# Places of rows in expert lists by a maximum over classes from PSUM, and the slot matrices' low halves made in two parts

## The chip, the cores and the metric

One core of a Trainium2 chip. Its engines run side by side, each with its own instruction stream, and meet only at semaphores: TensorE (PE) multiplies matrices into PSUM, VectorE (DVE) and ScalarE (ACT) work element by element, GpSimd (POOL) does small work and issues indirect DMAs, SyncE (SP) issues plain ones. PSUM has eight banks, written here as `ps[:, bank, column]`. The metric is the time of the whole program on the device in microseconds, the median of several executions.

## The reference

The input `x` is 4 x 3584 x 192. Three layers follow each other on its 14,336 rows:

```python
attn = causal_conv(x, softmax(weight))            # 8 heads, 7 taps
logits = attn @ phi                               # 32 slots = 8 experts x 4
d, c = softmax(logits, 0), softmax(logits, 1)
slot_in = d.T @ attn
slot_out[e] = relu(slot_in[e] @ w1[e]) @ w2[e]
x = c @ slot_out                                  # rows of the second layer
noisy = x @ w_gate + log1p(exp(x @ w_noise)) * noise
top2 = the two largest of the 8 in each row; g = softmax of the two
out[row] = sum over k of g[k] * (relu(x[row] @ t_w1[top2[k]]) @ t_w2[top2[k]])
```

So every row goes through exactly two of eight experts in the last layer.

## The kernel before, in words

A row lies at (p, t): partition p of 128, column t of 112. The program has four parts: the convolution and the first layer (0 to about 160 us), the choice of experts (to about 190), the sorting of rows into blocks of 128 rows (to about 245), and the expert passes over these blocks, most of the time. The change lies in the sorting.

Each row has one of 28 classes, one for each pair of experts. All rows of a class are to lie together, in blocks of 128. Each row's place is counted in this way:

- DVE makes the one-hot table `oh` (class x column, L1178, four parts). PE counts each class in each column by 28 one-column products (L1665), DVE casts these to `col16` (L1190), and a product with ones gives the whole count of each class in each partition (`sum_ps`, L1673).
- DVE works out blocks and first blocks of each class from the counts in `cnt` (L1192 to L1206): counts are shifted by 7 for whole blocks, two scans (L1199) add them up, the first block of each class goes to `first16` (L1201), and the last step releases `starts_ready`.
- PE adds up the place of every row for every class, in banks 0 to 6, four classes to a bank: a triangle of ones times the one-hots (rows of the class in lower partitions, L1669), 28 products that add the columns before (L1676), and the class starts times 128 (L1680, `rank_ps`).
- DVE multiplies each bank with the one-hots (L1211), so that only the own class is left, adds up the 28 classes in a tree (L1219 to L1223), casts, and splits the place into block (`pos_h[:, 0]`) and row in the block (`pos_h[:, 1]`).
- Beside this PE turns the class starts into columns (L1684, `starts_ps`); DVE copies them (`ctr`, L1214, and `cls_col[:, 6:8]`, L1215) and compares (`past`, L1216, L1217); PE finds from these where each block lies (L1691, L1692) and which expert it has (L1694); DVE adds a ramp and spreads it to `cell_of` (L1229).
- A loop of 14 groups of 8 columns (from L1242) makes one-hots of block and row on DVE, ACT scales one of them by the partition's number (L817), and PE adds up the table of rows from them (L1706). From the table POOL gathers rows (L632), from the array `pay` in memory, which holds each row's 32 centres `cg` and its two gates.

Two more pieces of work stand in the same stretch. The low halves of the slot matrices, `a_low(i)` (L1106, four, each reads one of banks 0 to 3, which the places then reuse, so PE waits for `a_lo` 4 before L1669), go by SP's copies (L522) to `a3`. The gates: DVE compares the two chosen experts (L1185, two compares), adds and takes a reciprocal (L1187, L1188); POOL multiplies and writes them into `cg` (L620 to L625), then SP writes `cg` to `pay` (L529).

The order on each engine is written out by hand. A `step(...)` on DVE or POOL waits until the instruction has ended before the next begins.

## Time and profile before

| | |
|---|---|
| median of 3 executions | 850.67 us (850.02 to 851.01) |
| the profiled execution's own time | 850.94 us |
| its span, first to last instruction | 849.2 us |
| PE busy | 789.8 us (93%) |
| DVE busy | 644.1 us (76%) |
| ACT busy | 479.6 us (56%) |
| POOL busy | 353.5 us (42%) |
| mean granted clock of PE | 0.956 of full speed |

The span is the time from the first to the last instruction of the core; the time of the execution has a little around it. Busy shares are means over the whole program. In a timeline each line is an instruction or a run of like ones, with its start from the span's beginning, how long it took, its engine, line, what it writes and reads, and in brackets how long the engine stood idle before it and what ended that. The granted clock is given as a share of 2.4 GHz: 0.50 is 1.2 GHz.

### The profile page before, as it was taken

The page shows a single profiled execution, that of the slowest core. Times are in us where ns is not written, and L with a number is a line of the kernel's source. Part 1 is how long each engine was busy: PE and PEld are TensorE (multiplying, and loading weights), DVE is VectorE, ACT ScalarE, POOL GpSimd, SP SyncE. Part 2 cuts the span into 40 slices and gives each one's busy share as a digit, 9 for nine tenths or more (in the row PEclk, how much of TensorE's full clock was granted, in tenths as well). Part 3 has the DMA queues.
Part 4 walks back from the last instruction along what each step waited for, and adds up shares of the span by engine and source line. Part 5 has one row for each costly group of instructions (what it writes and reads, how often), then busy time and mean ns, then how long its engine had stood idle before and what let it go on. Part 6 is the DMA issues. An engine that isn't in the chain of part 4 may idle for free. (4 is left out here: it accounts for less than half of the span.)

```text
span 849.2 us, 25473 instructions
## 1 busy us (share of the span) xinstructions
PE 789.8 (93%) x7465; PEld 582.5 (69%) x7466; DVE 644.1 (76%) x1642; ACT 479.6 (56%) x1057; POOL 353.5 (42%) x393
## 2 busy tenths in 40 slices
PE   4999988865969999999999999999999999999994
PEld 3555553724437888877777777777777777777773
DVE  6787775599958988877777777777777777777772
ACT  2566565141645555556666666666666666666662
POOL 6000001001032323335566566666665666666642
PEclk9999997775879999999999999999999999999998
DMA  8999979945022333333444444444454444444541
GB/s 239 260 299 329 340 199 261 266 109 170 1 61 78 84 87 97 88 108 104 116 105 114 115 107 111 112 110 111 107 116 115 107 111 109 114 107 111 117 109 21
DMA packets 98724, 115.21 MB, mean 136 GB/s; under 512 B 13088, under 2 KB 71824, under 8 KB 98544
## 3 DMA queue, kind: packets, MB, share of 16 engines
q1 hardware_dynamic: 80512, 97.59, 40.7%
q0 software_dynamic: 17536, 16.91, 12.0%
q8 instruction: 30, 0.49, 0.3%
q14 instruction: 22, 0.18, 0.1%
q10 hardware_dynamic: 624, 0.04, 0.0%
HBM read 39.74 MB, written 27.77 MB: 80 GB/s over the span
## 5 line engine op out<-in xcount | busy, mean ns | idle before, releaser
L1752 PE MATMUL ps<-w2hl,x_ring 128*128 x1848 | 339.3, 326 | 0.0
L829 ACT ACTIVATE x_ring<-ps 128x512 f16<-128x512 f32 x462 | 250.7, 595 | 108.2 <-PE ps L1731 105.3
L1374 DVE SCALAR_TENSOR_TENSOR x_ring<-ps,x_ring 128x512 f16<-128x512 f32 x462 | 297.2, 685 | 17.7 <-ACT x_ring L829 14.1
L632 POOL DMA_INDIRECT stage<-pay_rows,row_id x146 | 142.6, 977 | 256.8 <-PE ps L1731 190.0
L1752 PEld LDWEIGHTS ps<-w2hl,x_ring 128*128 128x128 f16 x1848 | 171.0, 98 | 90.9 <-issue 1.0
L646 POOL DMA_INDIRECT out_rows<-x_ring,row_out x146 | 182.5, 1250 | 58.3 <-issue 42.5
L1756 PE MATMUL ps<-w2hl,x_ring 128*128 x1848 | 190.9, 247 | 1.0 <-DVE x_ring L1374 1.0
L1756 PEld LDWEIGHTS ps<-w2hl,x_ring 128*128 128x128 f16 x1848 | 159.9, 98 | 31.5 <-DVE x_ring L1374 1.6
L1731 PE MATMUL ps<-c,x_ring 96*128 96x128 f16 x1848 | 142.5, 220 | 0.5 <-DVE c L1367 0.5
L835 ACT ACTIVATE x_ring<-ps,scl 128x192 f32<-128x192 f32 x146 | 61.3, 420 | 116.1 <-PE ps L1756 116.1
L1731 PEld LDWEIGHTS ps<-c,x_ring 96*128 96x128 f16 x1848 | 120.8, 98 | 1.0 <-issue 0.7
L1367 DVE COPY c<-ps 96x256 f16<-96x256 f16 (+1 forms) x146 | 37.9, 259 | 98.5 <-PE ps L1721 98.0
L1384 DVE SCALAR_TENSOR_TENSOR x_ring<-ps,scl,x_ring 128x192 f32<-128x192 f32 x146 | 60.4, 413 | 15.9 <-ACT x_ring L835 14.0
L846 ACT ACTIVATE stage<-stage 128x64 f16<-128x64 f32 x170 | 49.7, 347 | 8.6 <-DMA stage<-pay_rows,row_id 8.6
L617 POOL TENSOR_TENSOR cg<-cg,rst 128x256 f32<-128x256 f32 x14 | 10.1, 722 | 106.1 <-DVE rst L962 106.1
L1721 PE MATMUL ps<-ident,stage 128*96 128x128 f16 x231 | 37.3, 221 | 6.0 <-DVE stage L1392 6.0
L1447 PE MATMUL ps<-x_ring,cv_room 128*128 128x384 f32 x104 | 41.7, 499 | 0.0
L1392 DVE SCALAR_TENSOR_TENSOR stage<-stage 128x32 f16<-128x32 f32 x170 | 34.5, 244 | 3.8 <-ACT stage L846 3.8
L817 ACT ACTIVATE stage<-gate_room,pidx 128x1112 f16<-128x1112 f16 x14 | 17.1, 1224 | 29.3 <-DVE gate_room L1242 29.3
L1706 PE MATMUL ps<-stage 128*128 128x278 f16 x112 | 28.3, 431 | 5.7 <-ACT stage L817 5.7
L692 ACT ACTIVATE w2hl<-ps,w_st 128x384 f32<-128x384 f32 x28 | 14.7, 576 | 29.0 <-PE ps L1459 29.0
L1473 PEld LDWEIGHTS ps<-ident,w2hl 128*96 128x96 f32 x224 | 23.8, 126 | 7.4 <-issue 6.5
(352 smaller groups left out, 703.8 us busy)
## 6 DMA issues: line engine op xcount, KB each, us to landing
x_ring<-a_room SPq DMA_DIRECT2D x231, 192.0 KB
out_rows<-zero SPq DMA_DIRECT2D x14, 768.0 KB, 8.6
stage<-in_moe_w SPq DMA_DIRECT2D x13, 768.0 KB, 8.3
x_ring<-in_x SPq DMA_DIRECT2D x6, 1536.0 KB, 12.2
a_room<-in_moe_w SPq DMA_DIRECT2D x8, 768.0 KB, 10.1
x_ring<-in_moe_w SPq DMA_DIRECT2D x5, 768.0 KB, 12.4
stage<-pay_rows,row_id POOLq DMA_INDIRECT x146, 2.8
out_rows<-x_ring,row_out POOLq DMA_INDIRECT x146, 2.3
```

Of the source, the lines that this page charges most:

```text
L632: g.indirect_dma_start(crow[:, n % CR, :], None, pay[:, :], bass.IndirectOffsetOnAxis(ap=row_id[:, n:n + 1], axis=0)).then_inc(g_in[n % CR ...
L646: g.indirect_dma_start(out[:, :], bass.IndirectOffsetOnAxis(ap=row_out[:, n:n + 1], axis=0), y[:, n % 4, :], None, **added).then_inc(y_out ...
L829: a.activation(hh[:, m % 2, 4 * half:4 * half + 4, :].rearrange("p j q -> p (j q)"), ps[:, 2 + 2 * (m % 2) + half, :], ACT.Relu).then_inc( ...
L835: a.activation(y_lo[:, b % 2, :], ps[:, 6 + b % 2, D:2 * D], ACT.Copy, scale=sc(SC_UN)).then_inc(ylo_ready, 1)
L846: last = a.activation(csp[:, b % 4, k, 0:2, :], crow[:, b % CR, 0:NS].unsqueeze(1).to_broadcast([P, 2, NS]), ACT.Copy, scale=gate)
L1367: v.tensor_copy(c3[:, b % 2, 0:n, :].rearrange("p k q -> p (k q)"), ps[0:KS, 0, 0:n * P // 2].bitcast(F16)).then_inc(c3_ready, 1)
L1374: last = v.scalar_tensor_tensor(hl[:, m % 2, 4 * half:4 * half + 4, :].rearrange("p j q -> p (j q)"), ps[:, 2 + 2 * (m % 2) + half, :], 0. ...
L1384: v.scalar_tensor_tensor(y[:, b % 4, :], ps[:, 6 + b % 2, 0:D], sc(SC_UN), y_lo[:, b % 2, :], ALU.mult, ALU.add).then_inc(y_ready, 1)
L1447: t_.matmul(ps[:, cv_bank(r, g), 0:COLS], toep[:, h, :], x_ring[:, s % 2, :, h * GRP:(h + 1) * GRP], start=True, stop=False, skip_group_ch ...
L1731: mm = t_.matmul(ps[:, 2 + 2 * (m % 2) + j // 4, (j % 4) * P:(j % 4 + 1) * P], a3_blk[:, m % 4, j * P:(j + 1) * P], c3[:, b % 2, k, :], st ...
L1752: t_.matmul(ps[:, 6 + b % 2, 0:2 * D], hh[:, m % 2, j, :], w, start=k == 0 and j == 0, stop=False)
L1756: mm = t_.matmul(ps[:, 6 + b % 2, 0:D], hl[:, m % 2, j, :], w, start=False, stop=final and j == FJ - 1)
```

## The change

The triangle gets 32768 on its diagonal (`tri_own`, made by POOL in its preamble), so that in PSUM the own class of a row holds its place plus 32768 and every other class a number below it. DVE takes the maximum over the classes by two reductions straight from PSUM, banks 4, 5, 6 and then banks 0 to 3, takes the larger of the two, and masks the 32768 away. Products, tree and cast go.

PE works the banks in the order 4, 5, 6, 0, 1, 2, 3: two triangles stand before the sum, three behind it, and banks 2 and 3 come as a last part, after the last low half. DVE makes two of the four low halves before the counts and two behind the class starts; the compare of the experts, the gates' reciprocal and the other count steps are put behind them. The copies of starts and sums and the cell table go from DVE to ACT; the ramp is added on PE by one more product; the second compare becomes `1 - first` on POOL. The experts' products stand before the cells' on PE.

```diff
@@ -35,6 +35,7 @@
...
 BIG = 3e38
+OWN = 32768.0
 CODES = [s - 64.0 for s in (0, 1, 3, 7, 12, 20, 30, 44)]
@@ -76,6 +77,7 @@
...
     T2_ORDER = (4, 5, 6, 7, 2, 3, 0, 1)
+    RANK_BANKS = (4, 5, 6, 0, 1, 2, 3)
     MAX_AT = {0: 0, 1: 1, 2: 2, 4: 3, 8: 4, 9: 5, 10: 6, 11: 7}
...
@@ -133,6 +135,7 @@
...
         tri16 = sb("tri16", [P, P], F16)
+        tri_own = sb("tri_own", [P, P], F16)
         ones16 = sb("ones16", [P, P], F16)
...
@@ -209,7 +212,6 @@
...
         oh = gl[:, :, :].rearrange("p t e -> p (t e)").bitcast(F16)[:, 0:NCL * T].rearrange("p (c t) -> p c t", t=T)
-        rank = gates[:, 0:NCL * T].rearrange("p (c t) -> p c t", t=T)
         hot1 = gates[:, 0:NB * HG].bitcast(F16).rearrange("p (s h b t) -> p s h b t", s=2, h=2, t=HH)
...
@@ -595,6 +597,8 @@
...
             step(g.tensor_copy(tri16[:, :], tri[:, :]))
+            step(g.tensor_scalar(tri_own[:, :], ident16[:, :], OWN, None, ALU.mult))
+            step(g.tensor_tensor(tri_own[:, :], tri_own[:, :], tri16[:, :], ALU.add))
             step(g.memset(ones16[:, :], 1.0))
...
@@ -617,6 +621,7 @@
...
             pool.wait_ge(gate_inv, 1)
+            step(g.tensor_scalar(pr[:, 6, :], pr[:, 5, :], -1.0, 1.0, ALU.mult, ALU.add))
             step(g.tensor_scalar(gm[:, 0, :], gm[:, 3, :], C_SCALE, None, ALU.mult))
...
@@ -810,6 +815,13 @@
...
             a.activation(gm[:, 2, :], gm[:, 2, :], ACT.Exp).then_inc(m_exp, 1)
+            act.wait_ge(starts_ps, 1)
+            a.activation(cls_col[:, 6:8], ps[0:NCL, 7, 454:456], ACT.Copy).then_inc(sums_ready, 1)
+            a.activation(ctr[:, :, :], ps[0:NCL, 7, 450:454].unsqueeze(2).to_broadcast([NCL, 4, P]), ACT.Copy
+                         ).then_inc(m_exp, 1)
+            act.wait_ge(cell_ps, 1)
+            a.activation(cell_of[:, :, :], ps[:, 7, 64:64 + FP + LC].unsqueeze(2).to_broadcast([P, FP + LC, HH]), ACT.Copy
+                         ).then_inc(m_exp, 1)
...
@@ -1179,55 +1191,53 @@
...
                     v.tensor_tensor(gm[:, 2, :], gm[:, 1, :], gm[:, 0, :], ALU.subtract).then_inc(m_diff, 1)
-            for i in range(E // 2):
-                a_low(i)
-            for k in range(2):
-                step(v.tensor_tensor(pr[:, 5 + k, :], pick[:, k, :], pick[:, 1 - k, :], ALU.is_lt))
-            dve.wait_ge(m_exp, 1)
-            step(v.tensor_scalar(gm[:, 3, :], gm[:, 2, :], 1.0, EPS, ALU.add, ALU.add))
-            v.reciprocal(gm[:, 3, :], gm[:, 3, :]).then_inc(gate_inv, 1)
+            a_low(0)
+            a_low(1)
             dve.wait_ge(col_ps, 1)
...
             dve.wait_ge(sum_ps, 1)
-            step(v.tensor_copy(cnt[:, 2, :], ps[:, 7, NS:NS + NCL]))
             cnt_i = cnt[:, 18:20, :].bitcast(I32)
-            step(v.tensor_scalar(cnt[:, 3, :], cnt[:, 2, :], P - 1.0, None, ALU.add))
-            step(v.tensor_copy(cnt_i, cnt[:, 2:4, :]))
+            sums = ps[:, 7, NS:NS + NCL]
+            step(v.tensor_scalar(cnt_i[:, 1, :], sums, P - 1.0, None, ALU.add))
+            step(v.tensor_copy(cnt_i[:, 0, :], sums))
             step(v.tensor_scalar(cnt_i, cnt_i, 7, None, ALU.arith_shift_right))
             step(v.tensor_copy(cnt[:, 4:6, :], cnt_i))
-            for r in range(2):
+            for r in (1, 0):
                 step(v.tensor_tensor_scan(cnt[:, 6 + r, :], ones[:, 0:NCL], cnt[:, 4 + r, :], 0.0, ALU.mult, ALU.add))
+                if r == 1:
+                    v.tensor_tensor(first16[:, :], cnt[0:1, 7, :], cnt[0:1, 5, :], ALU.subtract).then_inc(first_ready, 1)
+            a_low(2)
+            a_low(3)
+            step(v.tensor_copy(cnt[:, 2, :], sums))
             step(v.tensor_tensor(cnt[:, 8:10, :], cnt[:, 6:8, :], cnt[:, 4:6, :], ALU.subtract))
-            v.tensor_copy(first16[:, :], cnt[0:1, 9, :]).then_inc(first_ready, 1)
             step(v.tensor_scalar(cnt[:, 10:12, :], cnt[:, 6:10:2, :], float(FP), None, ALU.min))
...
                                    ).then_inc(starts_ready, 1)
-
-            for k in range(NCL // 4):
-                dve.wait_ge(rank_ps, k + 1)
-                v.tensor_tensor(rank[:, 4 * k:4 * k + 4, :], ps[:, k, 0:4 * T].rearrange("p (c t) -> p c t", c=4),
-                                oh[:, 4 * k:4 * k + 4, :], ALU.mult).then_inc(rank_used, 1)
-            dve.wait_ge(starts_ps, 1)
-            step(v.tensor_copy(ctr[:, :, :], ps[0:NCL, 7, 450:454].unsqueeze(2).to_broadcast([NCL, 4, P])))
-            v.tensor_copy(cls_col[:, 6:8], ps[0:NCL, 7, 454:456]).then_inc(sums_ready, 1)
+            step(v.tensor_tensor(pr[:, 5, :], pick[:, 0, :], pick[:, 1, :], ALU.is_lt))
+            dve.wait_ge(m_exp, 1)
+            step(v.tensor_scalar(gm[:, 3, :], gm[:, 2, :], 1.0, EPS, ALU.add, ALU.add))
+            v.reciprocal(gm[:, 3, :], gm[:, 3, :]).then_inc(gate_inv, 1)
+
+            def top_rank(part, lo, n):
+
+                v.tensor_reduce(pr[:, 1 + part, :], ps[:, lo:lo + n, 0:4 * T].rearrange("p k (c t) -> p t k c", c=4),
+                                AX.XY, ALU.max).then_inc(rank_used, 1)
+            dve.wait_ge(rank_ps, 3)
+            top_rank(0, 4, 3)
+            dve.wait_ge(m_exp, 2)
             v.tensor_scalar(past[:, 0:FP], col_iota[0:NCL, 0:FP], ctr[:, 0, 0:1], None, ALU.is_ge).then_inc(past_ready, 1)
             v.tensor_scalar(past[:, FP:], col_iota[0:NCL, FP:], ctr[:, 1, 0:1], None, ALU.is_ge).then_inc(past_ready, 1)
-            dve.wait_ge(rank_used, NCL // 4)
-            step(v.tensor_tensor(rank[:, 0:14, :], rank[:, 0:14, :], rank[:, 14:28, :], ALU.add))
-            step(v.tensor_tensor(rank[:, 0:7, :], rank[:, 0:7, :], rank[:, 7:14, :], ALU.add))
-            step(v.tensor_tensor(rank[:, 0:3, :], rank[:, 0:3, :], rank[:, 3:6, :], ALU.add))
-            step(v.tensor_tensor(rank[:, 0:2, :], rank[:, 0:2, :], rank[:, 2:7:4, :], ALU.add))
-            step(v.tensor_tensor(pos_f, rank[:, 0, :], rank[:, 1, :], ALU.add))
-            step(v.tensor_copy(pos_i[:, 0, :], pos_f))
+            dve.wait_ge(rank_ps, NCL // 4)
+            top_rank(1, 0, 4)
+            dve.wait_ge(rank_used, 2)
+            step(v.tensor_tensor(pos_i[:, 0, :], pr[:, 1, :], pr[:, 2, :], ALU.max))
             step(v.tensor_scalar(pos_i[:, 1, :], pos_i[:, 0, :], P - 1, None, ALU.bitwise_and))
-            step(v.tensor_scalar(pos_i[:, 0, :], pos_i[:, 0, :], 7, None, ALU.arith_shift_right))
+            step(v.tensor_scalar(pos_i[:, 0, :], pos_i[:, 0, :], 7, int(OWN) // P - 1, ALU.arith_shift_right,
+                                 ALU.bitwise_and))
             step(v.tensor_copy(pos_h[:, :, :], pos_i[:, :, :]))
-            dve.wait_ge(cell_ps, 1)
-            step(v.tensor_tensor(cell_of[:, :, :], ps[:, 7, 64:64 + FP + LC].unsqueeze(2).to_broadcast([P, FP + LC, HH]),
-                                 col_iota[:, :].unsqueeze(2).to_broadcast([P, FP + LC, HH]), ALU.add))
...
@@ -1238,6 +1248,8 @@
...
                     return iota_g[:, 0:n, :].unsqueeze(1).to_broadcast([P, 2, n, HH])
+                if isinstance(g, int) and g == 0:
+                    dve.wait_ge(m_exp, 3)
                 wait(dve, hot_p, g - 1)
...
@@ -1253,7 +1265,7 @@
...
             eid_s = eid[:, 2 * PRE:].rearrange("p (s x) -> p s x", x=3)
-            dve.wait_ge(sums_ps, 1)
+            dve.wait_ge(cell_ps, 1)
             step(v.tensor_copy(cls_col[:, 8:12], ps[0:NCL, 7, 444:448]))
...
@@ -1664,37 +1676,58 @@
...
             mm.then_inc(col_ps, 1)
-            pe.wait_ge(a_lo, E // 2)
-            for k in range(NCL // 4):
-                t_.matmul(ps[:, k, 0:4 * T], tri16[:, :], oh[:, 4 * k:4 * k + 4, :].rearrange("p c t -> p (c t)"),
+            def places(k):
+
+                t_.matmul(ps[:, k, 0:4 * T], tri_own[:, :], oh[:, 4 * k:4 * k + 4, :].rearrange("p c t -> p (c t)"),
                           start=True, stop=False, skip_group_check=True)
-                if k == 1:
-                    pe.wait_ge(col_ready, 1)
-                    t_.matmul(ps[:, 7, NS:NS + NCL], ones16[0:T, :], col16[:, :], start=True, stop=True
-                              ).then_inc(sum_ps, 1)
-            for c in range(NCL):
-                t_.matmul(ps[:, c // 4, c % 4 * T:(c % 4 + 1) * T], col16[:, c:c + 1].to_broadcast([T, P]),
-                          tri16[0:T, 0:T], start=False, stop=False, skip_group_check=True)
-            pe.wait_ge(first_ready, 1)
-            for k in range(NCL // 4):
+
+            def columns_before(k):
+
+                for c in range(4 * k, 4 * k + 4):
+                    t_.matmul(ps[:, k, c % 4 * T:(c % 4 + 1) * T], col16[:, c:c + 1].to_broadcast([T, P]),
+                              tri16[0:T, 0:T], start=False, stop=False, skip_group_check=True)
+
+            def class_starts(k):
+
                 t_.matmul(ps[:, k, 0:4 * T], row128[:, :], first16[:, 4 * k:4 * k + 4].unsqueeze(2).to_broadcast([1, 4, T]),
                           start=False, stop=True, skip_group_check=True).then_inc(rank_ps, 1)
+            now, late = RANK_BANKS[:5], RANK_BANKS[5:]
+            for k in now[:2]:
+                places(k)
+            pe.wait_ge(col_ready, 1)
+            t_.matmul(ps[:, 7, NS:NS + NCL], ones16[0:T, :], col16[:, :], start=True, stop=True).then_inc(sum_ps, 1)
+            pe.wait_ge(a_lo, 2)
+            for k in now[2:]:
+                places(k)
+            for k in now:
+                columns_before(k)
+            pe.wait_ge(first_ready, 1)
+            for k in now:
+                class_starts(k)
+            pe.wait_ge(a_lo, E // 2)
+            for k in late:
+                places(k)
+                columns_before(k)
+                class_starts(k)
             pe.wait_ge(starts_ready, 1)
...
             pe.wait_ge(sums_ready, 1)
+            pe.wait_ge(m_exp, 2)
             for j, mat in enumerate((0, 1, 3, 4)):
...
             pe.wait_ge(past_ready, 2)
-            t_.matmul(ps[:, 7, 64:64 + FP], ctr[:, 2, :], past[:, 0:FP], start=True, stop=True)
-            t_.matmul(ps[:, 7, 64 + FP:64 + FP + LC], ctr[:, 3, :], past[:, FP:], start=True, stop=True)
             for k, step_k in enumerate((4, 3)):
-                mm = t_.matmul(ps[0:1, 7, 208 + k * FP:208 + (k + 1) * FP], cls_col[:, step_k:step_k + 1], past[:, 0:FP],
-                               start=True, stop=True)
-            mm.then_inc(cell_ps, 1)
-            pe.wait_ge(rank_used, NCL // 4)
+                t_.matmul(ps[0:1, 7, 208 + k * FP:208 + (k + 1) * FP], cls_col[:, step_k:step_k + 1], past[:, 0:FP],
+                          start=True, stop=True)
+            t_.matmul(ps[:, 7, 64:64 + FP + LC], ones[0:1, 0:P], col_iota[0:1, :], start=True, stop=False,
+                      skip_group_check=True)
+            t_.matmul(ps[:, 7, 64:64 + FP], ctr[:, 2, :], past[:, 0:FP], start=False, stop=False, skip_group_check=True)
+            t_.matmul(ps[:, 7, 64 + FP:64 + FP + LC], ctr[:, 3, :], past[:, FP:], start=False, stop=True,
+                      skip_group_check=True).then_inc(cell_ps, 1)
+            pe.wait_ge(rank_used, 2)
             t_.matmul(ps[:, 6, 0:2 * NB], base_row[:, 0:P], base_row[:, P:], start=True, stop=True,
...
```

## Rows read from the trace of the kernel before

**Rows 1.** Stretches: length, busy time of each engine (instructions), granted clock, DMA share, GB/s.

```profile
192.07:212.22 20.15, 11.29 (x87) 7.51 (x86) 18.50 (x45) 1.56 (x2) 3.63 (x8) 0.58 0.59 179
196.51:200.70 4.19, 4.17 (x31) 3.07 (x32) 3.56 (x13) 0.00 (x0) 3.63 (x8) 0.50 0.89 201
200.70:203.00 2.30, 2.29 (x25) 1.25 (x22) 1.80 (x5) 0.00 (x0) 0.00 (x0) 0.96 0.88 202
212.22:240.05 27.83, 25.69 (x103) 12.15 (x104) 27.57 (x43) 17.14 (x14) 0.00 (x0) 0.90 0.00 1
```

**Rows 2.** DVE timeline: start, us, line, out<-in, idle before and what ended it.

```profile
192.07 2.72 DVE L1106 SCALAR_TENSOR_TENSOR x_ring<-ps,sk,x_ring 128x512 f16<-128x512 f32 x4
...
195.57 0.85 DVE L1188 RECIPROCAL gm<-gm 128x112 f32<-128x112 f32 x1
...
196.77 0.19 DVE L1192 COPY cnt<-ps 128x28 f32<-128x28 f32 x1 [0.30 <-PE ps L1673]
...
197.84 0.29 DVE L1197 CAST cnt<-cnt 128x56 f32<-128x56 int32 x1
198.17 0.54 DVE L1199 TENSOR_TENSOR_SCAN cnt<-ones,cnt 128x28 f32<-128x28 f32 x2
198.75 0.47 DVE L1200 TENSOR_TENSOR cnt<-cnt 128x56 f32<-128x56 f32 x1
...
201.45 3.81 DVE L1211 TENSOR_TENSOR gate_room<-ps,gate_room 128x448 f32<-128x448 f32 x7 [0.47 <-PE ps L1680]
...
206.29 1.77 DVE L1219 TENSOR_TENSOR gate_room<-gate_room 128x1568 f32<-128x1568 f32 x1
...
210.07 0.28 DVE L1223 TENSOR_TENSOR wins<-gate_room 128x112 f32<-128x112 f32 x1
...
211.45 0.73 DVE L1229 TENSOR_TENSOR cell_of<-ps,col_iota 128x556 f16<-128x556 f32 x1
212.22 0.74 DVE L1242 TENSOR_TENSOR gate_room<-cell_of,wins 128x1112 f16<-128x1112 f16 x1
```

**Rows 3.** PE timeline, matmuls, of the same stretch.

```profile
190.69 2.74 PE L1665 MATMUL ps<-ones,gate_room 128*112 128x1 f16 x28 [4.04 <-DVE gate_room L1178]
...
196.53 0.21 PE L1673 MATMUL ps<-col,ones 112*128 112x28 f16 x1 [0.74 <-DVE col L1190]
196.57 2.03 PE L1669 MATMUL ps<-gate_room,tri 128*128 128x448 f16 x5
198.39 2.73 PE L1676 MATMUL ps<-tri,col 112*128 112x112 f16 x28
201.06 1.50 PE L1680 MATMUL ps<-first,row 1*128 1x448 f16 x7
202.48 0.50 PE L1684 MATMUL ps<-ident,cnt 128*28 128x1 f32 x12
...
206.54 0.72 PE L1691 MATMUL ps<-halo,stage 28*128 28x85 f32 x2
...
207.57 0.72 PE L1694 MATMUL ps<-halo,cls_col 28*1 28x85 f32 x4
```

**Rows 4.** DVE reductions by line and form: total us, mean ns, idle before.

```profile
L923 DVE TENSOR_REDUCE w2m<-a_room 128x1 f32<-128x1536 f32 x4 | 7.0, 1742 | 0.0
...
L1007 DVE TENSOR_REDUCE nm_min<-ps 128x32 f32<-128x128 f32 x1 | 0.3, 291 | 0.7 <-PE ps L1566 0.7
```

**Rows 5.** ACT timeline: the first scaling of the table loop.

```profile
213.00 1.22 ACT L817 ACTIVATE stage<-gate_room,pidx 128x1112 f16<-128x1112 f16 x1 [19.36 <-DVE gate_room L1242]
```

**Rows 6.** POOL timeline: the first work behind its preamble, and the first gather.

```profile
36.66 0.62 POOL L617 TENSOR_TENSOR cg<-cg,rst 128x256 f32<-128x256 f32 x1 [18.24 <-DVE rst L962]
...
244.60 1.20 POOL L632 DMA_INDIRECT stage<-pay_rows,row_id  x1 [43.90 <-DVE row_out L1272]
```

**Rows 7.** SP timeline: issue of the write of centres and gates to memory.

```profile
203.52 0.38 SPq L529 DMA_DIRECT2D pay_rows<-cg  x1
```

**Rows 8.** DMA issues of 190 to 260 us: size, median us to landing.

```profile
pay_rows<-cg SPq DMA_DIRECT2D x1, 1904.0 KB, 6.1
```

## The prediction

> **What bounds the kernel now.** I read the stretches first. From 192.07 (the first low half of a slot matrix) to 212.22 us (the first one-hot compare of the table loop) DVE is busy 18.50 of 20.15 us, while PE has 11.29, ACT 1.56 and POOL 3.63; in the loop behind it, 212.22 to 240.05, DVE is busy 27.57 of 27.83 [rows 1]. So in both DVE sets the pace, and the second does not care when it begins. Everything that the change moves lies in the first.
>
> In the DVE timeline [rows 2] the reader is to see one unbroken chain: four low halves, the class counts, seven products of rank and one-hot (3.81), an adding tree that runs from 206.29 to the last sum at 210.07 (3.78), five steps to the halves of the positions (210.07 to 211.45) and the cell table (0.73). Its only two waits inside are 0.30 (for the column sums) and 0.47 (for the first rank bank). PE's timeline [rows 3] explains both: it waits for DVE, works from 196.57 on without a gap, and hands over the first finished bank just after DVE is through with the counts. What shortens DVE's chain here therefore moves everything behind it, until PE or ACT is late.
>
> **The change part by part**, walked from 192.07, where the one-hots end and which nothing in the change touches. Times are of the profiled execution.
>
> *To the sums.* DVE now makes two low halves, 2 x 0.68 (four take 2.72), to 193.43, and then the cast of the column counts, about 0.15. PE's 28 column products end at 190.69 + 2.74 = 193.43; behind them two triangle products now stand ahead of the sum. Five of those begin at 196.57 and the next kind at 198.39, so 0.365 each: 194.16, and 0.21 for the sum gives 194.37 [rows 3]. DVE starts on it at 194.40, having waited about 0.8 where it waited 0.30 before.
>
> *Counts up to the class starts.* Add, copy, shift at 0.22 each (the copy from PSUM at 196.77 is followed 0.22 later by the next), the cast back 0.33 (197.84 to 198.17), one scan 0.29 (half of 198.17 to 198.75), a subtraction 0.22: 1.50, so the starts stand at 195.90 [rows 2].
>
> *What is put behind them.* The other scan 0.29, two low halves 1.36: 197.55. Then seven small steps (copy, difference, minimum, three differences, starts). The trace had six of them and a cast in 2.23 (198.75 to 0.47 before 201.45); at 0.22 each seven are 1.54. I take 1.65, near the low end, because POOL no longer works beside them: DVE's difference at 198.75 took 0.47 for 56 elements, the sum at 210.07 0.28 for 112, and POOL was busy at the first and idle at the second [rows 1, 2]. 199.20. One compare (0.31; the second goes to POOL), the add 0.25 and the reciprocal 0.85: 200.61.
>
> *The maxima in place of products and tree.* The trace shows no reduction that crosses PSUM banks. It shows one of 1536 adjoining elements at 1.742 us and one of 128 taken from PSUM with a stride of 32 at 0.291 [rows 4]: 1.03 ns an element and 0.16 fixed, the strided one on the same line. So 3 banks (1,344 elements) 1.54 and 4 banks (1,792) 2.01. Below that nothing points: a maximum has to read every element, and no row here reads one in less. Above it I bound by PSUM's dearest row, the product at 3.81 / 7 = 0.54 a bank, which is 1.2 ns an element, or by a second pass for each element, 2.06 ns: +0.5 to +3.2 in all. I take the line of the two rows, since both are the same operation.
> With 0.03 between instructions the first ends at 202.18; two small compares 0.44, 202.62; the second maximum, 204.66. Four steps remain of the five between 210.07 and 211.45, 0.276 each, 1.10: 205.76. The products, the tree, the cast and the cell table are gone from DVE, and so are the copies of starts and sums.
>
> *POOL beside them.* POOL's gate work starts at the reciprocal, now 200.61 and not 196.51, and has nine operations for eight (4.19 x 9/8 = 4.7): it ends near 205.3, beside the maxima and the first of the four steps. A stretch like that of the 56-element difference costs 0.2; that nothing stretches is possible too. I add 0.2: first compare at 205.96.
> The Trainium skill, "SBUF — State Buffer", section "Who interferes with whom", says that a DVE reduction never contends with GpSimd on this chip, while a DVE operation with both inputs in SBUF does contend with a GpSimd one that reads. By that, the 4.7 us are moved from under differences to under reductions, and only the last maximum of two rows could be caught; the sum would stay as it is or be 0.2 less. The stretched difference above agrees with its second half; no row before has a reduction beside POOL.
>
> *Costs set at nothing.* New waits: ACT waits for the start products and the cell products, and behind it stands only the loop's first scaling, which needs DVE's first compare anyway; PE waits for ACT's copies, and behind it stand the cell products and the first lookup. ACT takes over the copies of sums and starts and the cell table. It is idle for 19.36 us before the loop's first scaling, which takes 1.22 for 1,112 elements [rows 5]; by that 512 cost about 0.6 and 556 about 0.65. PE: the three first banks. After the sum 3 x 0.365, 20 small products (28 from 198.39 to 201.06, 0.095 each) 1.91, three class starts of the same width 1.10: 198.5, and DVE asks at 200.61. Slack 2.1. The two late banks and the start products come next and are the thin cover: see the first rival. The cell products follow the compares (202.62): 1.75 as from 206.54 to 208.29 and one more pair, at most 0.72, then ACT 0.65 and two handovers 0.1: 205.85, level with DVE's own 205.76 to 205.96. So I cost the move at nothing with no slack at all. The two operations added to POOL's preamble cost some 0.8 there, in front of an idle time of 18.24 [rows 6].
> SP: its copies of the slot matrices wait for the last low half, 2.8 later; the write of the gates to memory waits for POOL, 4.6 later, so its issue slips from 203.52 to at most 208.1 [rows 7] and lands 6.1 later [rows 8], at 214.2. The first gather needs it. It ran at 244.60, released by DVE's last table row [rows 6], and would run near 238. Slack 24.
>
> **Sum.** 212.22 - 205.96 = 6.26 us. Loop, table, gathers and expert passes follow as they are. The profiled execution took 850.94 (span 849.2 and 1.74 around it): 844.7. The median shown is 0.27 below that execution, so I predict 844.4.
>
> **The rivals.**
> *PE's clock leaves the late banks late.* PE runs at half clock (0.50, 1.2 GHz) from 196.51 to 200.70 and at 0.96 in the next stretch, having worked back to back since 196.57 [rows 1, 3]. In the new order it works back to back from 190.69, so the rise should come earlier, by some 3 to 6 us. If it came only at 202, two late banks take 2 x (0.365 + 4 x 0.095 + 0.365) = 2.2 from 199.2 on, the twelve start products up to 1.1 (0.50 at full clock), ACT's two copies 0.9: 203.4 where DVE stands ready at 202.18. The compares and the second maximum then wait 1.2, the cells too: gain 5.1, 845.6. At full clock (0.21 a class start) the late banks need 1.2 and all is there at 201.9. For it: the 0.50 in the rows. Against: PE's work is now denser and earlier.
> *The maxima are dearer.* Crossing banks or the order (rows first, classes within) could cost. At 2.06 ns an element +3.2: gain 3.0, 847.6. For it: no row shows such a pattern. Against: the stride of 32 cost nothing.
> *Slower.* The same place decides: 3,136 elements are read alone on DVE's chain, in front of everything. The gain of 6.26 is used up where an element costs 1.03 + 6.26 / 3.136 = 3.0 ns; from 3.6 ns on the kernel is slower by more than 0.2%, and at 4.1 (four passes) it is 844.4 + 3.07 x 3.136 = 854.0. Against: the dearest reading of PSUM in the rows is 1.2.
> *The gain is hidden.* If a later step hung on the gates' write or on the copies of the slot matrices, the time would stay at 850.7. It would need the 24 us of slack to be gone.
>
> **How the numbers follow.** The forecast 0.64, clock 0.16, dearer maxima 0.13, hidden 0.04, slower 0.03. The forecast's own range: without POOL's stretch, with 1.54 for the seven steps and a clock that rises before the sum (0.3) it is 0.6 lower, and the three runs shown spread by 0.5 to either side: 843.2 to 845.2. The clock's case lies at 845.6; dear maxima by the 1.2 ns of the product add 0.5, and half of their case lies below 846.6. So 843.1 to 846.8 leaves out about 2 in 10. Faster by over 0.2% (1.7 us, about what a measurement of this kernel can tell from no change) is every case but the last two and a corner of the dear maxima: 0.93; same 0.04, slower 0.03.
>
> **What would show it.** The first compare of the loop near 206 and no adding tree; two DVE reductions of 1.5 and 2.0 us from PSUM; a wait of about 0.8 before the counts and none before the first maximum; PE's clock at full before 201; ACT's cell copy ending within 0.3 of the last position step; the gates' write landing long before the first gather. Wrong it would be if a reduction took over 2.5, or if DVE stood before the compares with the class starts or the loop for more than 1 us.

## The result and the profile after

The changed kernel takes 845.76 us (843.75 to 846.79), the kernel before 850.84 in the same runs: a ratio of 0.9937 (95% interval 0.9928 to 0.9947), faster by about 5.1 us. The profiled execution took 845.18 with a span of 843.3, against 850.94 and 849.2.

The stretches of the changed kernel come first: from the first low half to the first one-hot compare, the two stretches of clock that answer to [rows 1], and the table loop. The columns are those of [rows 1].

```profile
192.16:206.82 14.66, 13.26 (x89) 8.21 (x88) 11.54 (x32) 2.82 (x5) 3.74 (x9) 0.50 0.49 113
196.51:200.70 4.19, 4.19 (x21) 1.81 (x19) 3.92 (x13) 0.00 (x0) 0.48 (x2) 0.50 0.42 95
200.70:203.00 2.30, 1.91 (x18) 1.07 (x16) 0.76 (x1) 0.35 (x2) 1.98 (x5) 0.50 0.88 203
206.82:234.65 27.83, 25.70 (x103) 12.25 (x104) 27.58 (x43) 17.11 (x14) 0.00 (x0) 0.85 0.17 70
```

The stretch shrank from 20.15 to 14.66 us, by 5.49, while the loop kept its 27.83 to the hundredth. Of the 14.66 DVE is busy 11.54, so it now stands idle for 3.1 where it did for 1.65. And PE, busy for 13.26, has a granted clock of 0.50 in all three stretches up to the loop; in the kernel before it was 0.96 from 200.70 to 203.00 [rows 1].

DVE's timeline of the changed kernel, answering to [rows 2]:

```profile
192.16 1.40 DVE L1118 SCALAR_TENSOR_TENSOR x_ring<-ps,sk,x_ring 128x512 f16<-128x512 f32 x2
...
194.35 0.19 DVE L1201 TENSOR_SCALAR cnt<-ps 128x28 int32<-128x28 f32 x1 [0.61 <-PE ps L1698]
...
195.50 0.18 DVE L1208 TENSOR_TENSOR first<-cnt 1x28 f16<-1x28 f32 x1
...
195.83 1.41 DVE L1118 SCALAR_TENSOR_TENSOR x_ring<-ps,sk,x_ring 128x512 f16<-128x512 f32 x2
...
197.37 0.22 DVE L1212 TENSOR_TENSOR cnt<-cnt 128x56 f32<-128x56 f32 x1
...
199.20 0.85 DVE L1222 RECIPROCAL gm<-gm 128x112 f32<-128x112 f32 x1
199.97 1.49 DVE L1226 TENSOR_REDUCE wins<-ps 128x112 f32<-128x1344 f32 x1
203.32 0.25 DVE L1231 TENSOR_SCALAR halo<-col_iota,stage 28x85 f32<-28x85 f32 x1 [1.86 <-ACT stage L820]
...
203.66 2.00 DVE L1226 TENSOR_REDUCE wins<-ps 128x112 f32<-128x1792 f32 x1
205.69 0.28 DVE L1236 TENSOR_TENSOR wins<-wins 128x112 int32<-128x112 f32 x1
...
206.82 0.74 DVE L1254 TENSOR_TENSOR gate_room<-cell_of,wins 128x1112 f16<-128x1112 f16 x1
```

The products (3.81) and the tree (3.78) are gone; in their place stand two reductions of 1.49 and 2.00. Between them lies what the sum did not have: 1.86 us of waiting for ACT. Who keeps ACT is seen on PE, answering to [rows 3], and in ACT's own timeline:

```profile
190.78 2.75 PE L1677 MATMUL ps<-ones,gate_room 128*112 128x1 f16 x28 [3.74 <-DVE gate_room L1190]
...
197.24 2.04 PE L1692 MATMUL ps<-first,row 1*128 1x448 f16 x5
...
200.55 0.55 PE L1681 MATMUL ps<-gate_room,tri_own 128*128 128x448 f16 x1
...
201.89 0.72 PE L1714 MATMUL ps<-ident,cnt 128*28 128x1 f32 x12
...
205.43 0.58 PE L1728 MATMUL ps<-halo,stage 28*128 28x54 f32 x2
```

```profile
202.65 0.16 ACT L819 ACTIVATE cls_col<-ps 28x2 f32<-28x2 f32 x1 [8.92 <-PE ps L1714]
202.71 0.57 ACT L820 ACTIVATE stage<-ps 28x512 f32<-28x512 f32 x1
206.05 0.63 ACT L823 ACTIVATE cell_of<-ps 128x556 f16<-128x556 f32 x1 [2.76 <-PE ps L1728]
```

PE goes from 190.78 to 202.6 without a gap and has the start products at 201.89, behind both late banks; ACT's copies follow at once, and DVE's compares at 203.32. Each class start takes 0.4 here, at half clock (five in 2.04); at full clock it took 0.21 (seven in 1.50 in [rows 3]).

POOL and SP, answering to [rows 6] and [rows 7], show what was costed at nothing:

```profile
200.14 0.28 POOL L624 TENSOR_SCALAR wins<-wins 128x112 f32<-128x112 f32 x1 [65.12 <-DVE gm L1222]
...
204.09 0.43 POOL L630 TENSOR_TENSOR cg<-wins 128x112 f32<-128x112 f32 x1
239.20 1.20 POOL L637 DMA_INDIRECT stage<-pay_rows,row_id  x1 [34.68 <-DVE row_out L1284]
```

```profile
205.95 0.36 SPq L531 DMA_DIRECT2D pay_rows<-cg  x1
```

The gates end at 204.5 and their write is issued at 205.95; the first gather, at 239.20, is released by DVE's last table row as before (34.68 <-DVE), not by that write.

### The profile page after: what moved, and what is told of

It reads as the page before. It is cut to its first block and busy times, and to the rows that moved or that the text cites. A ratio compares the mean times of both kernels' runs of the same rounds, so it can differ in the third digit from the quotient of the medians.

```text
span 843.3 us, 25471 instructions
## 1 busy us (share of the span) xinstructions
PE 790.8 (94%) x7467; PEld 583.1 (69%) x7468; DVE 637.3 (76%) x1628; ACT 480.8 (57%) x1060; POOL 354.7 (42%) x396
## 5 line engine op out<-in xcount | busy, mean ns | idle before, releaser
L916 DVE TENSOR_SCALAR w2hl<-ps,w_st 128x384 f32<-128x384 f32 x28 | 16.6, 615 | 16.3 <-PE ps L1471 16.0
```

## The experiments

Two lengths are read from each profile: the way, from the start of the first low half to the first one-hot compare (20.15 before, 14.66 in the changed kernel), and the wait before the compares. Several expectations count from PE's first count product instead, which in most versions begins about 1.4 us earlier (21.53 before, 16.04 in the changed kernel). What lies behind the way does not move with it: span less first compare is 637.0 before, 636.5 in the changed kernel, and 635.7 to 637.0 in all the experiments. The start of the way itself varies from profile to profile (191.62 to 192.85 in the versions without idle products), which is one source of the spread between executions.

**The changed kernel again.**

> The changed kernel itself once more, on the same chip as the others of this call, for a second profile. Theory A (one-row products in the middle of PE's work keep its clock at half in this stretch): again 0.50 from 190.7 to past 205, a wait of 1.5 to 2.0 us before the compares, 15.8 to 16.3 us from the first count product to the first compare of the loop (16.04 in its first profile; 21.53 in the kernel before, 14.47 with full rows), time 845 to 846.5. Theory B (chance): the clock rises somewhere between 196 and 204 this time, the wait is under 1.0 and the way 14.5 to 15.5.

845.07 us (843.74 to 846.14), 0.9941 (0.9927 to 0.9954). This profile of the same program goes another way; three of its stretches (columns as above), then its DVE timeline:

```profile
193.40:196.00 2.60, 2.60 (x16) 1.44 (x16) 1.79 (x10) 0.36 (x2) 0.00 (x0) 0.50 0.00 0
196.80:197.05 0.25, 0.25 (x7) 0.16 (x5) 0.25 (x1) 0.00 (x0) 0.00 (x0) 1.00 0.00 0
197.50:200.50 3.00, 2.67 (x28) 1.34 (x26) 2.76 (x10) 0.30 (x2) 0.29 (x1) 0.94 0.52 118
```

```profile
201.75 2.00 DVE L1226 TENSOR_REDUCE wins<-ps 128x112 f32<-128x1792 f32 x1
203.78 0.45 DVE L1236 TENSOR_TENSOR wins<-wins 128x112 int32<-128x112 f32 x1
204.27 0.41 DVE L1237 TENSOR_SCALAR wins<-wins 128x112 int32<-128x112 int32 x1
...
205.28 0.74 DVE L1254 TENSOR_TENSOR gate_room<-cell_of,wins 128x1112 f16<-128x1112 f16 x1
```

The clock rises near 196.7 (a mean of 0.94 from 197.50 to 200.50; in the first profile it is 0.50 there), no wait stands before the compares, the way is 13.07, and the execution took 843.74, the fastest of its five. So theory B is right of this profile, though the median lies where theory A had it: the kernel runs with and without the rise, and the two profiles differ by 1.59 us in the way and 1.44 in the time. The other executions may divide in the same way: of the eleven of both runs three lie at 843.7 to 844.2 and eight at 845.0 to 846.8.

The rise came before the first class start, which begins at 197.05 here:

```profile
197.05 1.12 PE L1692 MATMUL ps<-first,row 1*128 1x448 f16 x5
```

In the first profile the clock was still at 0.50 when they began, at 197.24, and it stayed there up to 215.0. Up to the first class start PE does the same products in both; why the clock rose ahead of it in one and not in the other, these runs do not show.

**Class starts with full rows.** The product that adds a class's start is one row deep (128 times the start). Ones over 128 partitions times equal copies of the start give the same sum.

```diff
-first16 = sb("first16", [1, NCL], F16)
+first16 = sb("first16", [P, NCL], F16)
...
-v.tensor_tensor(first16[:, :], cnt[0:1, 7, :], cnt[0:1, 5, :], ALU.subtract)
+v.tensor_tensor(first16[:, :], cnt[:, 7, :], cnt[:, 5, :], ALU.subtract)
...
-t_.matmul(ps[:, k, 0:4 * T], row128[:, :], first16[:, 4 * k:4 * k + 4].unsqueeze(2).to_broadcast([1, 4, T]),
+t_.matmul(ps[:, k, 0:4 * T], ones16[:, :], first16[:, 4 * k:4 * k + 4].unsqueeze(2).to_broadcast([P, 4, T]),
```

> The changed kernel with the class starts as products of 128 rows (ones times 128 equal copies of the starts) and not of one row (128 times the starts); widths, order and results are the same. In the changed kernel's trace PE's clock stayed at 0.50 from 190 to 214 us though PE was busy for 12.1 of the 12.9 us up to 205, while in the kernel before it rose at 200.9. Theory A: the one-row products, which now stand in the middle of PE's work, do not lift the clock; with full rows the clock rises between 198 and 205, DVE's wait of 1.86 us before the compares falls below 1.0, the first one-hot compare comes at 205.5 to 206.3 (206.82 in the changed kernel), time 844.2 to 845.3. Theory B: the rows are no matter, the clock rises when it happens to; it stays at 0.50 to the loop, the wait stays 1.7 to 2.0 and the time 845 to 846.5.

843.63 us (842.77 to 844.15), 0.9920 (0.9907 to 0.9934). Two of these stretches and DVE's timeline of this version:

```profile
193.40:196.00 2.60, 2.60 (x20) 1.79 (x19) 1.99 (x9) 0.00 (x0) 0.00 (x0) 0.50 0.00 0
197.50:200.50 3.00, 2.18 (x33) 1.43 (x31) 2.84 (x7) 0.64 (x2) 0.77 (x2) 1.00 0.69 157
```

```profile
201.16 2.00 DVE L1226 TENSOR_REDUCE wins<-ps 128x112 f32<-128x1792 f32 x1
...
204.70 0.74 DVE L1254 TENSOR_TENSOR gate_room<-cell_of,wins 128x1112 f16<-128x1112 f16 x1
```

The clock is up, the wait gone, the way 13.08, and the time is below what theory A had. Since the changed kernel can do that too, it was taken once more:

> The version with class starts of 128 rows once more, for a second profile and on the same chip as the others of this call. Theory A (full rows let the clock rise whenever the chip next looks): the clock is at 1.0 by 200.5 again, DVE's wait before the compares 0.6 or less, way 13.0 to 13.7, time 843.0 to 844.2. Theory B (the first profile had luck, as the changed kernel's second one had): 0.50 to past 203 and a way near 14.7.

843.67 (843.51 to 844.25), 0.9920 (0.9905 to 0.9935): clock 1.0 from 197.50 to 200.50, way 13.08, theory A by its numbers. But this clock had risen at 196.4, before the first class start at 196.94, so the second profile says nothing about the rows of the class starts. What does is a clock still at half when the class starts begin. With full rows there are four such profiles (the first one here and three below, none with idle products); they began at 196.55, 197.61, 198.04 and 196.74, and the clock rose at 197.1, 199.0, 198.5 and 197.2. With one row there are three (the first of the changed kernel, and two versions below, one with the start products earlier and one with the low halves together), and in none of them did it rise before the loop. The times agree: 842.8 to 844.3 in nine executions with full rows, 843.7 to 846.8 in eleven of the changed kernel.

**A stream of idle products ahead of the counts**, 128 rows deep and, in a second kernel, one row deep; it changes no result.

```diff
+def warm(n):
+    for _ in range(n):
+        t_.matmul(ps[:, 4, 0:4 * T], tri16[:, :], c_all[:, 0:4, :]...)      # first kernel: 128 rows
+        t_.matmul(ps[:, 4, 0:4 * T], row128[:, :], c_all[0:1, 0:4, :]...)   # second kernel, in its place: one row
...
+pe.wait_ge(codes_ready, E + NCL)
+warm(20)
 pe.wait_ge(part_max, E + 1)
...
+warm(18)
 for c in range(NCL):
```

> The changed kernel with 38 idle triangle products (128 rows, 448 columns, into bank 4, which the places overwrite) in PE's idle time between the slot matrices and the class counts, 20 before the product with the largest sum and 18 behind it. They change no result. Theory A (half clock is what makes PE late): the clock is 1.0 at 190.7 and stays up through the places; the wait for the sum falls from 0.61 to 0.3 or less, the wait of 1.86 before the compares is under 0.2, the first compare at 204.3 to 205.0, time 842.8 to 844.2 if the class counts begin as before. Theory B (PE's order is what makes it late, the clock only a part): the wait before the compares stays over 0.8 and the first compare comes at 205.8 or later. If the idle products run at half clock they last into the counts and everything is up to 3 us later: then it tells nothing.

> The changed kernel with 38 idle products of 448 columns in PE's idle time before the counts, as in the run with the idle triangles, but each one row deep and not 128. Theory A (depth counts): the clock falls to 0.50 before 190.7 or stays so, where the 128-row stream held 1.0; the way from the first count product to the first compare is then near 16 us as in the changed kernel, or longer where the stream itself runs at half clock into the counts. Theory B (a busy PE is enough): clock 1.0 through 190.7 to 196 as with 128 rows, the way 13.8.

With 128 rows: 843.86 (842.54 to 845.04), 0.9928 (0.9915 to 0.9942), way 12.65, the first compare at 204.59 and a wait of 0.28 for the sum, none before the compares: theory A, half clock is what made PE late. With one row: one execution, 853.79, way 19.28. Stretches of the idle products, first of the deep stream and then of the shallow one:

```profile
187.00:190.70 3.70, 3.70 (x22) 2.14 (x21) 3.42 (x11) 1.23 (x3) 0.00 (x0) 1.00 0.00 0
```

```profile
184.00:199.00 15.00, 15.00 (x41) 5.60 (x39) 8.66 (x21) 4.67 (x8) 0.00 (x0) 0.50 0.00 0
```

Both keep PE busy without a gap. The deep stream held 1.00, the shallow one stood at 0.50 for 15 us. The two did not begin alike, though: the deep one began at 183.35 at full clock, while in the other kernel the clock had fallen at 183.2, before the shallow one began at 183.87. The last version of this section, which has the deep stream too, settles it, since there the clock had fallen at 183.0, before the stream began at 184.21:

```profile
184.20:186.30 2.10, 2.10 (x9) 0.89 (x7) 2.00 (x5) 0.69 (x2) 0.00 (x0) 0.50 0.00 0
187.00:190.70 3.70, 3.70 (x22) 2.14 (x21) 2.66 (x9) 0.16 (x1) 0.00 (x0) 1.00 0.00 0
```

So products of 128 rows lifted the clock where products of one row and as many columns did not, as theory A of the second kernel had it. From the first count product its way is 16.07, also as theory A had it; the kernel is slower because at half clock the stream lasted to 199.0, into the counts, a case that the expectation named. Depth alone is not enough either. In the kernel before, PE does 12 us of products of 128 rows in float32, 64 columns each (L1642), without a gap, and stays at half clock:

```profile
160.30:172.30 12.00, 12.00 (x56) 11.94 (x56) 6.12 (x13) 2.71 (x4) 0.00 (x0) 0.50 1.03 239
```

**Start products ahead of the late banks**: the four lines of the start products put before the loop over the late banks.

> The changed kernel with the twelve start products ahead of the two late banks on PE (they stood behind them). Theory A (DVE waits because the start products stand behind the late banks): they begin near 199.2 and not 201.9, ACT's copies end at 200.8, the wait of 1.86 us before the compares is gone, the second maximum begins when the late banks are done, near 202.7 (203.66 before), the first compare of the loop at 205.8 to 206.1, about 0.9 earlier than 206.82; time 844.6 to 845.3. Theory B (ACT or the count steps are what is late): the wait stays over 1.5 and the first compare within 0.3 of 206.82.

843.82 (843.11 to 845.50), 0.9928 (0.9914 to 0.9941). The clock stayed at 0.50 here, and yet DVE's timeline of this version shows:

```profile
200.23 1.49 DVE L1226 TENSOR_REDUCE wins<-ps 128x112 f32<-128x1344 f32 x1
...
202.92 2.02 DVE L1226 TENSOR_REDUCE wins<-ps 128x112 f32<-128x1792 f32 x1 [0.88 <-PE ps L1692]
...
206.19 0.74 DVE L1254 TENSOR_TENSOR gate_room<-cell_of,wins 128x1112 f16<-128x1112 f16 x1
```

The wait before the compares is gone; 0.88 stands before the second maximum, for the late banks. Way 13.75, 0.91 less than in the changed kernel's profile at the same clock: theory A by the timeline. The median is below the 844.6 to 845.3 that it had; its interval overlaps the changed kernel's.

**All low halves ahead of the counts** (`a_low(2)` and `a_low(3)` moved back up).

> The changed kernel with all four low halves ahead of the counts, as in the kernel before; all else as changed. Theory A (PE is what is late in the changed kernel, and the split keeps it supplied): column counts, sum and class starts come 0.8 to 1.3 later, the two late banks and the start products too, DVE waits as long before the compares; the way from the first count product to the first compare grows from 16.04 to 16.9 to 17.4, time 846.3 to 847.5. Theory B (DVE's sum of work decides): DVE loses its wait of 0.61 before the counts and the way shrinks or stays within 0.3; time 845 to 846.

845.40 (845.02 to 846.50), 0.9939 (0.9923 to 0.9954): as the changed kernel, which is the time that theory B had. In its profile, again at half clock and the slowest of its four executions (846.50), theory A holds by DVE's timeline:

```profile
195.96 0.19 DVE L1201 TENSOR_SCALAR cnt<-ps 128x28 int32<-128x28 f32 x1 [0.30 <-PE ps L1696]
...
204.93 0.25 DVE L1229 TENSOR_SCALAR halo<-col_iota,stage 28x85 f32<-28x85 f32 x1 [3.17 <-ACT stage L820]
...
208.43 0.74 DVE L1252 TENSOR_TENSOR gate_room<-cell_of,wins 128x1112 f16<-128x1112 f16 x1
```

DVE's wait before the counts falls from 0.61 to 0.30, but the one before the compares grows from 1.86 to 3.17; way 15.58 (16.97 from the first count product). The split is worth 0.9 in this profile; what it is worth in the median of executions these runs do not settle.

**The kernel before with the maxima alone.** The triangle with 32768 on its diagonal, products and tree replaced by two reductions, everything else as before.

> The kernel before with the maxima alone: the triangle with 32768 on its diagonal, two reductions (banks 0 to 3, then 4 to 6) in place of seven products and the adding tree; the low halves, the count steps, the gates, the copies and the cell table stay on DVE in the order of before. Theory A (the maxima carry most of the gain, and the rest of the change gave little because PE became late): reductions 2.0 and 1.5 us, first compare of the loop at 208.3 to 208.9 (212.22 before), gain 3.4 to 3.9 us, time 846.8 to 847.6. Theory B (the moves to ACT and the split carry it): the first compare at 210 or later, gain under 2.5.

847.28 (846.78 to 847.53), 0.9963 (0.9949 to 0.9977). DVE's timeline of this version:

```profile
201.97 2.02 DVE L1215 TENSOR_REDUCE wins<-ps 128x112 f32<-128x1792 f32 x1 [0.33 <-PE ps L1684]
...
205.01 1.54 DVE L1215 TENSOR_REDUCE wins<-ps 128x112 f32<-128x1344 f32 x1
...
208.49 0.74 DVE L1246 TENSOR_TENSOR gate_room<-cell_of,wins 128x1112 f16<-128x1112 f16 x1
```

Way 15.73, 4.42 less than before. The time fell by 2.8 against the runs beside it, less than theory A had, and by 3.7 between the profiled executions. Against the 5.1 us of the whole change the maxima alone carry more than half of the gain.

**Copies and cell table back on DVE**, with full class starts.

> The version with class starts of 128 rows, with the copies of starts and sums and of the cell table back on DVE (the ramp stays on PE). Theory A (with the clock up DVE decides, and what ACT took over was worth its price on DVE): two copies 0.67 + 0.15 and the cell table 0.75 longer, way 14.5 to 14.8 (13.08 with full rows), time 844.7 to 845.5. Theory B (they hide in DVE's waits): way under 13.8.

844.75 (844.59 to 845.91), 0.9935 (0.9920 to 0.9950). DVE's timeline of this version, with the copy of the starts and the cell table:

```profile
201.04 0.66 DVE L1223 COPY stage<-ps 28x512 f32<-28x512 f32 x1
...
205.45 0.74 DVE L1236 CAST cell_of<-ps 128x556 f16<-128x556 f32 x1
206.23 0.74 DVE L1248 TENSOR_TENSOR gate_room<-cell_of,wins 128x1112 f16<-128x1112 f16 x1
```

Way 14.42, just below what theory A had, and 1.34 more than with ACT doing them: theory A in kind. It is less than the 1.55 that the three take on DVE, because DVE's last steps come later by then: POOL's gate work has ended, and two of them take 0.28 and 0.22 and not the 0.45 and 0.41 that they take beside it (a compare takes 0.15 longer in turn).

**Sum first, then starts first, then the stream as well**, on top of full class starts: the sum's product moved ahead of the first two triangles; then the start products ahead of the late banks too; then the idle triangles.

> The version with class starts of 128 rows, and the product that gives the class sums ahead of the first two triangles on PE and not behind them. With full rows the clock was up by 198 and DVE the engine that decides, its one wait being the 0.61 before the counts. Theory A: that wait falls to 0.25 to 0.35 and the way from the first count product to the first compare from 14.47 to 14.1 to 14.25, time 843.0 to 843.7 (843.63 with full rows alone). Theory B (PE loses what DVE wins, since PE now stands idle until the sum and its places come 0.5 later): a wait of 0.3 or more appears before a maximum or the compares and the way stays at 14.4 or grows.

> The version with class starts of 128 rows and the sum's product first, and now also the twelve start products ahead of the two late banks. With the sum first alone DVE waited 0.30 for the sum and 0.50 before the compares (its clock rose only at 199), and the way from the first low half to the first compare of the loop was 13.17 (20.15 in the kernel before, 14.66 and 13.07 in the changed kernel's two profiles). Theory A (the start products are the last thing that PE is late with): no wait over 0.1 before the compares even where the clock rises late, way 12.6 to 12.8, time 842.3 to 843.0. Theory B (the late banks take their place): a wait of 0.4 or more before the second maximum, way 13.0 or more.

> The same version with the 38 idle triangles of 128 rows ahead of the counts. Theory A (DVE alone decides once PE is in time): full clock at 190.7 to 197, no wait but 0.3 for the sum, way 12.6 as with idle triangles alone (12.65), no faster than the version without them by more than 0.3: 842.2 to 843.0. Theory B (a faster clock also shortens what follows, as the class counts): way under 12.4 or time under 842.0.

Sum first: 842.89 (842.58 to 843.17), 0.9909 (0.9894 to 0.9925). The wait for the sum fell to 0.30, but in its profile the clock rose only at 199, and 0.50 stood before the compares, as its DVE timeline shows:

```profile
194.12 0.19 DVE L1201 TENSOR_SCALAR cnt<-ps 128x28 int32<-128x28 f32 x1 [0.30 <-PE ps L1696]
...
201.75 0.25 DVE L1231 TENSOR_SCALAR halo<-col_iota,stage 28x85 f32<-28x85 f32 x1 [0.50 <-ACT stage L820]
```

From the first count product it is 14.56: what theory B had, by its numbers. Starts first as well: 843.04 (842.50 to 843.77), 0.9912 (0.9897 to 0.9927), no wait but that for the sum, way 12.77: theory A, its time missed by 0.04. With the stream: 843.71 (842.23 to 844.05), 0.9911 (0.9898 to 0.9925), way 12.69 as theory A had it, the median 0.7 above what it expected. Their intervals end at 0.9925 to 0.9927, where those of the changed kernel begin (0.9927 and 0.9928): all three beat the kernel before, and by their medians the changed one by some 2 us. Against each other and against full rows alone (0.9920) the times do not tell them apart.

## Why the prediction was right, and where it was not

The direction and the place were right, and 845.76 lies in the range, 1.4 above the 844.4 that was forecast. The first compare, forecast at 205.96, came at 206.82 in one profile and at 205.28 in the other. Only the second is the forecast's path, with smaller terms. The first has a wait of 1.86 that the sum did not have, longer than the 1 us that the prediction named as a sign of being wrong; that its first compare is still no more than 0.9 late is luck, since the other terms came out 1.0 smaller.

*DVE sets the pace and the loop does not care.* Shown: the loop took 27.83 again, and what is behind the way lay between 635.7 and 637.0 in all versions.

*To the sums.* Forecast: a wait of 0.8, the start at 194.40. Measured: 0.61, 194.35.

*The counts.* Forecast 195.90 for the class starts, measured 195.68. The seven small steps took 1.57 (1.65 forecast, 2.23 for six and a cast in the kernel before): the difference of 56 elements took 0.22 without POOL beside it, and 0.47 with POOL in [rows 2].

*The gates.* The reciprocal began the next step 0.77 after its start, not 0.85, and the first maximum began at 199.97 and not 200.61.

*The maxima.* 1.49 and 2.00 against 1.54 and 2.01: the line through the two rows [rows 4] holds across banks, and the dearer bounds fall. With them falls the slower rival. The prediction's reading that "the stride of 32 cost nothing" did not follow from its rows, since two points always lie on one line; a row of the kernel before that it did not show bears it out, a reduction of 128 adjoining elements from PSUM that takes the 0.29 of the strided one:

```profile
188.63 0.29 DVE L1096 TENSOR_REDUCE scl<-ps 128x1 f32<-128x128 f32 x1
```

*POOL beside them.* I added 0.2. The reductions were not stretched: they took the same beside POOL as in the version with the maxima alone, where POOL had finished (2.02 and 1.54). That is what the Trainium skill, "SBUF — State Buffer", "Who interferes with whom", says of reductions. The last four steps were not stretched either in the first profile, where the wait had put them behind POOL's end at 204.5 (the first took 0.28, as in [rows 2]). But in the second profile, where POOL worked to 204.6, the first two took 0.45 and 0.41 and not 0.28 and 0.22: 0.36 in all, more than the 0.2. So it was in every profile in which they ran beside POOL, and in none in which POOL had ended. The second of the two has a single input, so the maximum of two rows was not the only step that could be caught.

*The step that failed: "The two late banks and the start products come next and are the thin cover", and with it "the rise should come earlier".* I gave 0.64 to the case in which PE's clock is up before 201, and 0.16 to the rival in which it is not. I reasoned that PE's work was denser and began earlier. It is denser in time but not in depth: class starts one row deep now stand in its middle, and in these runs such products did not lift the clock. In the kernel before, the clock had risen (200.8) ahead of the class starts (201.06). The runs show a kernel that goes both ways. With the rise, ahead of the class starts and 4.1 us earlier than in the kernel before, the way is 13.07, and its executions reach 843.7; that is the forecast case, somewhat better than its 13.89. Without it the late banks took 2.7 (2.2 in the rival's sum) and the class starts were compared at 203.32 (203.4 there); DVE stood ready 0.7 earlier than forecast, so the wait is 1.86 and not 1.2, and the way 14.66. The median, 845.76, is next to the rival's 845.6: the case with the small chance seems to be the commoner one. Why some executions of the changed kernel come near 847, above the 845.18 of the profile without the rise, was not traced.

*What lies at nothing.* SP's copies, the gates' write and POOL's preamble did cost nothing that shows (the way began at 192.16, 192.07 before). The cell products ended at 206.0 and ACT's table at 206.7, 0.1 before DVE was ready at 206.82: level, as forecast.

*The range.* The forecast's own range adds up to 843.3 to 844.9 and not to 843.2 to 845.2; the range of all cases, 843.1 to 846.8, does not hang on it.

## What to carry to other kernels

When a tuned chain on one engine is cut, ask at once which engine is late next, and at which clock it will do its work: here the maxima alone gave more than half of the gain, and moving work off DVE beyond that gave its full worth only when PE was in time. Products of one row keep PE busy, but here they let it stay at half clock; where a sum over equal rows gives the same value, full rows took no longer (0.35 against 0.36 us for one class start at full clock) and were worth more than a microsecond. One profile shows one of the ways that such a place can go: the spread of the executions (843.7 to 846.8 here) hints at another, and a second profile shows it.

## What the runs showed of the hardware

- A busy PE was not enough for full clock; the rows of the products counted too. A stream of one-row products of 448 columns, without a gap, stood at 0.50 (1.2 GHz) for 15 us; under the same stream with 128 rows the clock rose from 0.50 to 1.00 (2.4 GHz). Rows were not all that counted: float32 products of 128 rows and 64 columns stood at 0.50 for 12 us without a gap. What else did is open. The Trainium skill, "TensorE: Matmul & The Clock Gate", "Part 1: The HAM clock gate (the "warmup" mystery)", says that activity releases the throttle and speaks of how busy PE has been; the measurement decides, and being busy was not enough.
- A maximum over classes that reads PSUM with a stride of 112 columns and across three or four banks costs what the line of [rows 4] (0.16 and 1.03 ns an element) gives for adjoining ones, within 0.05 us (1,344 elements 1.49, 1,792 elements 2.00), also while PE writes other banks.
- Beside POOL's gate work DVE's reductions from PSUM kept their time (2.00), while a maximum of two rows of 112 elements in SBUF took 0.45 and not 0.28, and a mask of 112 integers 0.41 and not 0.22.
